# Another order of the transfers of q, k, v and weights in the attention stage of a fused fp32 kernel

### What is the reference?

```python
B, H, S, D = 2, 8, 768, 64
scores = q @ k.transpose(0, 1, 3, 2) / sqrt(D)
rel = pos[:, None] - pos[None, :]
keep = (pos[None, :] < n_global) | ((rel >= 0) & (rel < n_local))   # n_global 8, n_local 96
a = softmax(where(keep, scores - slope * dist, -1e9))
x = (a @ v)                       # to (B, S, H * D), D_model = 512
u = x + token_mlp(x)              # w_tok1, w_tok2
x = u + relu(u @ w_ch1) @ w_ch2   # 512 -> 1536 -> 512
h = relu(x @ w_in)                # then a gated spatial block with w_spatial, b_spatial, w_out
```

### What does the change do?

SyncE's loop over the pairs is put in another order. Pair n's queries and keys are issued ahead of pair n-1's values; then SyncE waits until pair n's queries and keys have landed (behind the last pair, until its values have landed), and only then issues the weight pieces that belong to pair n-1. The waits that guard the buffers are as they were: `scores_ready` for pair n-2's scores, and for pair n-1's values `o_ready` of pair n-3. Nothing else in the kernel differs.

```diff
@@ -465,14 +465,19 @@
             sp.wait_ge(flag_ready, 1)
             fast = sp.value_load(flag[0:1, 0:1], min_val=0, max_val=1)
             with sp.If(fast):
-                for n in range(2, PAIRS):
-
-                    sp.wait_ge(scores_ready, PB * (n - 1))
-                    load_qk(n)
-                    sp.wait_ge(o_ready, PB * (n - 1))
-                    load_v(n)
-                    for s in behind_pair(n):
-                        load_piece(sp, s)
+                for n in range(2, PAIRS + 1):
+                    if n < PAIRS:
+                        sp.wait_ge(scores_ready, PB * (n - 1))
+                        load_qk(n)
+                    if n > 2:
+                        sp.wait_ge(o_ready, PB * (n - 2))
+                        load_v(n - 1)
+                        if n < PAIRS:
+                            sp.wait_ge(qk_landed[n % 2], 32 * (n // 2 + 1))
+                        else:
+                            sp.wait_ge(v_landed[(n - 1) % 2], 16 * (n // 2))
+                        for s in behind_pair(n - 1):
+                            load_piece(sp, s)
             with sp.Else():
                 for s in range(1, EARLY_END):
                     load_piece(sp, s)
```

### Where does the old version spend its time?

The page is one execution under the profiler, slowest core; times in us unless marked ns, Lnnn a source line. Parts: engine busy times, 40 slices in busy tenths (PEclk is TensorE's granted clock), DMA queues, the critical chain, the costliest instruction groups (busy, mean ns, idle before and its releaser), DMA issues.

```text
span 467.8 us, 6889 instructions
## 1 busy us (share of the span) xinstructions
PE 459.9 (98%) x2627; PEld 396.2 (85%) x2627; DVE 186.7 (40%) x493; ACT 157.2 (34%) x407; POOL 120.4 (26%) x141
## 2 busy tenths in 40 slices
PE   8999989999999999999999999999999999999997
PEld 6778868899888888888888888888999898899985
DVE  7778877246322112411113211326882055114220
ACT  6988976356211110311112111324512123412112
POOL 7536868324222221400002200003670003300000
PEclk9999999999999999999999999999999999999999
DMA  8686690125121111000000000203000100100012
GB/s 289 228 320 229 232 341 11 29 88 187 62 67 46 45 45 46 0 1 0 1 0 0 1 0 1 67 0 125 1 1 0 69 0 1 67 1 0 1 46 90
DMA packets 14194, 32.05 MB, mean 69 GB/s; under 512 B 1616, under 2 KB 3664, under 8 KB 14160
## 3 DMA queue, kind: packets, MB, share of 16 engines
q1 hardware_dynamic: 13872, 31.33, 19.3%
q10 hardware_dynamic: 288, 0.26, 0.2%
HBM read 28.44 MB, written 3.15 MB: 68 GB/s over the span
## 4 chain that ended last, share of the span: by engine, by line
PE 90%; DMA 6%; SPq 1%; ACT 1%; issue 0%; DVE 0%; DVEq 0%; ACTq 0%
PE ps L395 26%; PE ps L396 26%; PE ps L394 26%; DMA kk<-in_k_pairs 6%; PE ps L1211 3%; PE ps L1146 3%; PE ps L1192 3%; PE ps L1161 2%; PE ps L1289 1%; ACT prob L650 1%; SPq L375 0%; SPq L449 0%; SPq L454 0%; ACT probT L658 0%; ACT out_sb L788 0%
## 5 line engine op out<-in xcount | busy, mean ns | idle before, releaser
L1057 DVE SCALAR_TENSOR_TENSOR R_l<-ps,R_h 128x512 fp32r<-128x512 f32 x36 | 24.9, 692 | 131.9 <-ACT R_h L733 131.9
L733 ACT ACTIVATE R_h<-ps 128x512 fp32r<-128x512 f32 x36 | 21.4, 595 | 131.6 <-PE ps L396 131.6
L606 POOL TENSOR_TENSOR UT_l<-xsum,UT_h 128x512 fp32r<-128x512 f32 x12 | 16.9, 1420 | 132.4 <-ACT UT_h L724 132.4
L650 ACT ACTIVATE prob<-prob,neg_max 128x256 f32<-128x256 f32 (+1 forms) x96 | 45.8, 481 | 7.7 <-DVE neg_max L892 7.7
L394 PE MATMUL ps<-R_h,wc2a 128*128 128x512 f32 x96 | 37.3, 389 | 0.0
L395 PE MATMUL ps<-R_l,wc2a 128*128 128x512 f32 x96 | 37.3, 389 | 0.0
L396 PE MATMUL ps<-R_h,wc2a 128*128 128x512 f32 x96 | 37.3, 389 | 0.0
L892 DVE CUSTOM_DVE_ANT_0 prob<-ps,bias 128x256 f32<-128x256 f32 (+1 forms) x96 | 32.8, 397 | 5.7 <-PE ps L1161 5.7
L396 PE MATMUL ps<-wsp_h,Vn_l 128*128 128x384 f32 x96 | 32.1, 334 | 0.0
L394 PE MATMUL ps<-wsp_h,Vn_h 128*128 128x384 f32 x96 | 32.1, 334 | 0.0
L395 PE MATMUL ps<-wsp_l,Vn_h 128*128 128x384 f32 x96 | 32.1, 334 | 0.0
(11 more groups left out here) (155 smaller groups left out, 1118.3 us busy)
## 6 DMA issues: line engine op xcount, KB each, us to landing
vv<-in_v_pairs SPq DMA_DIRECT2D x8, 704.0 KB, 5.1
kk<-in_k_pairs SPq DMA_DIRECT2D x7, 704.0 KB, 7.8
staged<-in_moe_w_ch SPq DMA_DIRECT2D x19, 256.0 KB, 2.7
out<-out_sb SPq DMA_DIRECT2D x12, 256.0 KB, 2.0
qT<-in_q_pairs SPq DMA_DIRECT2D x7, 384.0 KB, 5.9
staged<-in_moe_w_spatial SPq DMA_DIRECT2D x9, 256.0 KB, 2.7
staged<-in_moe_w_in SPq DMA_DIRECT2D x8, 256.0 KB, 2.6
staged<-in_moe_w_tok SPq DMA_DIRECT2D x6, 256.0 KB, 5.8
```

Of the source, the lines that this page charges most:

```text
L606: pool.tensor_tensor(u, xsum[:, i % 2, :], UT[0][:, d, bass.ds(c * CH, CH)].bitcast(F32), ALU.subtract).then_inc(x2_lo, 1)
L650: act.activation(p, p, ACT.Exp, bias=neg_max[:, i % 2, u, h:h + 1], scale=-1.0, accum_out=den[:, n % 2, j, u, h:h + 1]).then_inc(probs_rea ...
L733: act.activation(R[0][:, f % 3, :], ps[:, 4 + f % 4, :], ACT.Relu).then_inc(ring_hi, 1)
L1057: dve.scalar_tensor_tensor(out=R[1][:, f % 3, :], in0=ps[:, 4 + f % 4, :], scalar=0.0, in1=R[0][:, f % 3, :].bitcast(F32), op0=ALU.max, op ...
```

### How fast was the old version?

| what | value |
|---|---|
| profiled execution, its own time | 469.63 us |
| its span in the trace | 467.8 us |
| TensorE (PE) busy in the span | 459.9 us, 98% |
| ScalarE (ACT) / VectorE (DVE) / GpSimd (POOL) busy | 34% / 40% / 26% |
| granted TensorE clock | full in every slice |
| TensorE's waits for keys, 0 to 130 us | 2.7 us in 4 waits, the longest 1.8 |
| pair's values: 704 KB, issue to landing, median | 5.1 us |
| pair's keys: 704 KB, issue to landing, median | 7.8 us |
| pair's queries: 384 KB, issue to landing, median | 5.9 us |
| share of the chain that ended last: PE / DMA of keys | 90% / 6% |

### What did the forecast say?

The prediction took TensorE to set the pace, with 2.24 us of idle waiting for keys as all the change could remove: 469.38 - 2.24 = 467.1 us, between 465.6 and 468.9.

### Faster or slower?

| | before | after |
|---|---|---|
| time, median of 5 runs each | 469.38 us (468.27 to 470.41) | 466.07 us (465.81 to 467.25) |
| profiled execution, its own time / span | 469.63 / 467.8 us | 465.84 / 464.0 us |
| TensorE busy | 459.9 us | 458.1 us |
| chain that ended last: PE / DMA of keys | 90% / 6% | 96% / 2% |

The account below looks back on a forecast made before the run.

Parts of the forecast that it names:

- The cause: Between 20 and 80 us, TensorE's idle time falls nearly all where the next pair's scores wait for keys, most at pair 7.
- 2.24 us in sum, and it is all that this change can take away: TensorE's idle time in three windows between 20 and 80 us, 0.40, 0.06 and 1.78 us, taken as the whole possible gain.
- The chance of a gain over half a per cent: For the whole kernel: faster by over 0.5% 0.46, within 0.5% 0.49, slower 0.05.
- Keys at 53.4 us: Pair 7's queries and keys leave SyncE's queue at 53.4 instead of 57.00 us, 3.6 us sooner, without values or pieces ahead.
- the pieces' delay: Weight pieces in SyncE's queue move back some 4 us, harmless because TensorE first reads them in the last of attention.
- The values' slack: Pair 5's values, issued at about 47.2 us, are first read 8.5 us later; median landing time 5.1 us; pair 3 alike.
- The forecast's way to 477 us: Values behind queries and keys take 13.6 us, landing 5.1 us late in pairs 3 and 5; called unlikely, slower given 0.05.

### Why was the prediction right, and where it was short?

**The cause was named rightly.** TensorE had stood waiting for the keys of pairs 3, 5 and 7, because these were issued behind the previous pair's values and two weight pieces, long after the buffers were free. The time from one two-batch step of scores to the next is 5.88 us where nothing is late; before, three steps took 6.56, 6.22 and 7.94 us, 3.08 us more in sum, and after the change all take 5.88. The median fell by 3.3 us, from 469.38 to 466.07, inside the range given (465.6 to 468.9). With only pair 7's keys issued early the kernel took 467.89 us (before 469.69 beside it), and that pair's step alone went from 7.94 to 5.88.

**The term that was too small: "2.24 us in sum, and it is all that this change can take away".** The sum was that of TensorE's idle time in the windows. It left out what a late transfer costs within time that is booked as busy. Pair 5 shows it best: its window had 0.06 us idle, its step was 0.34 us too long. Pair 7 had 1.78 idle and 2.06 of excess, pair 3 0.40 and 0.68. Each late pair cost 0.28 us more than its idle time, 0.84 us in all, and 2.24 + 0.84 = 3.08. The price sits in how busy time is booked: two batches of scores in one go count 1.79 us, the same two parted by a wait 1.13 + 0.93 = 2.06 us. TensorE's weight loads show it as well: after the first 26 us they waited 3.5 us for keys in the trace of before (0.8, 0.5 and 2.2), and none after. The chance of a gain over half a per cent was put at 0.46 for this reason; counted by the steps it would have been the likelier case.

**Keys at 53.4 us: nearly.** The forecast had pair 7's queries and keys leave at 53.4 us, as soon as the scores before had freed their buffers, 3.6 us sooner than before, and with no pieces ahead of them. They left at 52.01 and 52.49 us. The scores had ended at 49.85 + 1.93 = 51.8, since the whole stage was 1.6 us ahead; so the queries left 0.2 us behind them, where it had been 3.6. But two pieces did go ahead: they had been held until pair 6's keys landed, and so were issued at 51.17 us, just before pair 7's transfers. The keys landed after 6.6 us instead of 8.53, some 3.3 us before they were needed. With the same order and the pieces not held, the pieces went at 46.12 us and pair 7's keys took 4.9 us. So the wait that was to keep pieces out of the keys' way had set two of them just ahead of the next keys. That they cost the 1.7 us between 6.6 and 4.9 is likely but not shown; either way the keys were in time.

**Which half of the change did it.** The forecast gave the gain to the order, and counted the pieces' delay as harmless. With the new order and no wait for the landing the kernel took 466.04 us, the full gain: the wait is worth nothing there (466.07 with it). With the values first, the keys second, and the pieces behind, not held, it took 466.40, the same within the noise. So it is also enough to put the pieces behind the keys: 0.9 us less between the values' issue and the keys' and two pieces less ahead made pair 7's keys land at 61.5 us, before they were needed. That the order of the change adds anything over that is not shown. In the trace pair 5's step was 6.19 against 5.88 us, but the step of pair 3 differed by up to 0.9 us between traces of kernels that treat it alike.

**The values' slack held, but was thinner than stated.** They were given 8.5 us between issue and first use, and a landing time of 5.1. Pair 5's were issued at 45.92 us, behind pair 6's queries and keys, and took 6.9, to 52.8; the product before theirs ended at 53.02 + 1.05 = 54.1. That leaves 1.3 us and not 3.4. Pair 3's were issued at 28.30, took 5.5, and were read at 36.4. The forecast's way to 477 us, values that take 13.6 us, did not come: none of those from pair 2 on was waited for, and the slowest took 7.7 us (pair 4's, issued at 36.45).

**Not settled.** Pair 1's first scores began at 12.19 us before and 11.60 after, though their transfers are issued by the same code. In six more runs they began between 11.32 and 12.07, in either order of transfers, so it may well be chance; it would explain why the spans of the two traces differ by 3.8 us and the medians by 3.3.

### What carries over to other kernels?

Where work comes in equal steps, measure a wait by the length of the step, not by the engine's idle time: here each late transfer cost some 0.3 us more than the gap that the profile shows. Look at more than one trace before reading anything into a few tenths: the same step, with nothing changed for it, took 6.19, 6.56 and 7.08 us. In a queue that one engine issues in program order, put first what is needed first, and look for transfers whose own condition is met while the queue still waits for another's; here the keys were ready to go at 53.4 us and left at 57.5. A wait for a landing in that queue delays all that stands behind it: harmless with the urgent transfers ahead of it (466.04 without it, 466.07 with it), but with the values first it took the kernel from 466.40 to 472.01 us.

### What did the runs show of the hardware?

**A long wait is paid twice, through the clock.** With the values first and the pieces held until the keys had landed, TensorE idled 3.99 us before pair 7's scores. The granted clock fell from 1.00 to 0.50, that is from 2.4 to 1.2 GHz, and came back between 74 and 75 us; eight score matmuls that take 0.93 us at the full clock took 1.65. That step was 12.73 us, 6.85 over the cadence: 3.99 of idling, and 2.86 more, of which 0.28 is the hidden price above and the rest, about 2.6, is the half clock. With the pieces of pairs 4 to 6 issued behind attention's last values, TensorE waited 5.59 us for GpSimd's splits: the clock fell to 0.50 again, and the matmuls behind the wait started 0.43 us apart, and 0.23 us apart once it was back. The idle 1.78 us of the kernel before left the clock at 1.00. The Trainium skill, "TensorE: Matmul & The Clock Gate", section "HAM oscillation — how this bites in real kernels", describes the same course: a wait for a DMA lets the engine's clock drop, and the matmuls behind the wait start slow. The trace agrees.

**With more ahead of it in the queue a transfer landed later.** The 704 KB of pair 7's keys took 8.5 us from issue to landing with values and two pieces issued just ahead (before), 6.0 with the values ahead and pieces behind, and 4.2 with only their own queries ahead of them (only pair 7's keys early). The Trainium skill, "DMA: Bandwidth & Descriptors", section "Queues, rings and completion order", says that on each DMA engine descriptors are taken in the ring's order, while completion is not in that order in general. The three times agree with the first; no run here bears on the second. What is ahead is not all, though: in the changed kernel pair 4's and pair 6's keys each had their queries just ahead and the values 0.5 us behind, and took 4.2 and 5.7 us. Why is open.
